# Zeros written during attention, late expert results added by VectorE, and a down product with stationary weights in a fused attention and two-stage mixture-of-experts kernel

### What does this kernel compute?

```python
def _attn_ref(q, k, v, centroids):            # q, k, v: 2 x 8 x 768 x 64, 16 centroids per head
    q_assign = np.argmax(np.einsum('bhsd,hcd->bhsc', q_n, c_n), axis=-1)   # normalised
    k_assign = np.argmax(np.einsum('bhsd,hcd->bhsc', k_n, c_n), axis=-1)
    mask = q_assign[:, :, :, None] == k_assign[:, :, None, :]
    scores = np.where(mask, scale * np.matmul(q, k.transpose(0, 1, 3, 2)), -1000000000.0)
    ...
    return np.matmul(attn, v)

def _moe_ref(x, w_gate, w_noise, noise, w1, w2):   # x: 1536 x 512, E = 8, F = 1024
    noisy_logits = x @ w_gate + np.log1p(np.exp(x @ w_noise)) * noise
    top2 = ...                                     # two experts per token, gates by softmax of the two
    h = np.maximum(x[mask] @ w1[e], 0.0)
    out[mask] += top2_w[mask, k, None] * (h @ w2[e])

def _moe2_ref(x, w_gate, w1, w2, capacity):        # one expert per token, capacity 384
    out[i] = gate_w[i] * y[expert_idx[i], pos[i]]
```

### Which lines change?

It has four parts.

- The zeros: two pieces of the token rows and one of the results go out in each of the seven turns of the attention loop, and 12 of what were 25 pieces are left for behind it (one piece is written twice).
- The down product of experts 0 to 6: 128 columns of w2 are stationary and the 416 columns of the hidden layer stream. The result comes out turned; VectorE copies it from PSUM, and TensorE transposes it back in 16 pieces per unit, from where VectorE copies it out as before. Expert 7 keeps the old product.
- The late results: VectorE scales and adds all twelve tiles in one instruction each, where ScalarE scaled and GpSimd added the first eight. There are 8 buffers in place of 4, and the gathers of the last groups wait until the row buffers that they share are free. The second half of the first weight of stage 2 is prepared on ScalarE after six tiles of early results, and not after twelve.
- In stage 2 the low parts of the second half of expert 1's first weights come after all scatters, where they stood between them.

```diff
-UNITS = (2 * N + E * (U - 1)) // U
-LEAST_UNITS = -(-2 * N // U)
+UNITS = 2 * N // U + E
+LEAST_UNITS = max(E, -(-2 * N // U))
-AHEAD = 4
+AHEAD = 8
...
-                blank(rows[0][0:UNITS * U], ROW_BLANK, r - 1)
+                blank(rows[0], ROW_BLANK, r - 1)
+                blank(rows[0], ROW_BLANK, r + HEADS // 2 - 3)
+                blank(hidden_out[-(-N // U) * U:], RESULT_BLANK, r - 1)
             load_v(HEADS - 1, 1)
             for target, size, pieces in (
-                    (rows[0][0:UNITS * U], ROW_BLANK, range(HEADS // 2 - 1, ROW_BLANKS)), (rows[1][0:SPARE * P], 4 * WIDE, range(SPARE // 4)),
-                    (hidden_out[-(-N // U) * U:], RESULT_BLANK, range(RESULT_BLANKS)),
+                    (rows[1][0:SPARE * P], 4 * WIDE, range(SPARE // 4)),
+                    (hidden_out[-(-N // U) * U:], RESULT_BLANK, range(HEADS // 2 - 1, RESULT_BLANKS)),
                     (out[SPARE * P:], 4 * DM, range(NT // 4))):
...
+            def copy_down(u, d):
+                dve.wait_ge(down_done, DB * u + d + 1)
+                if d > 1:
+                    dve.wait_ge(down_turned, (DB - 1) * u + d - 1)
+                dve.tensor_copy(turned_y[d % 2], bank(2 + d % 2, U)).then_inc(down_copied, 1)
+
+            def next_rows(u):
+                for b in range(UB):
+                    split_rows(u + 1, b)
+                    copy_down(u, b)
...
+            next_rows(0)
+            with dve.Fori(1, first) as u:
+                copy_rows(u, 0)
+                copy_rows(u, 1)
+                for f in range(FB):
+                    hidden(u, f)
+                    if f < 2:
+                        copy_rows(u, 2 + f)
+                next_rows(u)
...
+                        if g == 1:
+                            units = gp.value_load(meta[0:1, COUNT:COUNT + 1], min_val=LEAST_UNITS, max_val=UNITS)
+                            gp.wait_ge(st[0].tile_turned, UB * units + UB)
+                            gp.sem_inc(passed, 1)
                         for t in group:
                             need(gp, combined, t - AHEAD + 1)
-                            gather_results(gp, 1, t, x_first[:, t % AHEAD, :]).then_inc(gathered_late[t], 16)
-                        for t in group:
-                            gp.wait_ge(scaled_late, t + 1)
-                            gp.tensor_tensor(x_tiles[:, t, :], x_first[:, t % AHEAD, :], x_tiles[:, t, :], ALU.add
-                                             ).then_inc(combined, 1)
+                            gather_results(gp, 1, t, late_rows[t % AHEAD]).then_inc(gathered_late[t], 16)
...
                         for t in range(3 * p, 3 * p + 3):
                             scatter(t, 0)
-                        low_parts(1, 1, 1, PIECES // 2 + p, PIECES // 2 + p + 1)
+                    low_parts(1, 1, 1, PIECES // 2, PIECES)
...
                     for t in range(NT):
+                        if t == NT // 2:
+                            high_parts(1, 0, 0, (1, 1), free=units_done(upto, whole), start=PIECES // 2)
                         act.wait_ge(gathered[t], 16)
                         act.activation(x_tiles[:, t, :], x_tiles[:, t, :], ACT.Copy,
                                        scale=gates[:, 0, t:t + 1]).then_inc(scaled_early, 1)
-                    high_parts(1, 0, 0, (1, 1), free=units_done(upto, whole), start=PIECES // 2)
-                    for t in range(EARLY):
-                        act.wait_ge(gathered_late[t], 16)
-                        act.activation(x_first[:, t % AHEAD, :], x_first[:, t % AHEAD, :], ACT.Copy,
-                                       scale=gates[:, 1, t:t + 1]).then_inc(scaled_late, 1)
...
                     def combine(t):
-                        dve.wait_ge(combined, t)
+                        dve.wait_ge(scaled_early, t + 1)
                         dve.wait_ge(gathered_late[t], 16)
-                        dve.scalar_tensor_tensor(out=x_tiles[:, t, :], in0=x_first[:, t % AHEAD, :],
+                        dve.scalar_tensor_tensor(out=x_tiles[:, t, :], in0=late_rows[t % AHEAD],
                                                  scalar=gates[:, 1, t:t + 1], in1=x_tiles[:, t, :],
                                                  op0=ALU.mult, op1=ALU.add).then_inc(combined, 1)
+                    combine(0)
+                    combine(1)
                     for t in range(NT):
-                        if t >= NT - 2 * (NT - EARLY) + 2 and t < NT - 2:
+                        if t < NT - 2:
                             combine(t + 2)
                         low_turned(dve, z, t)
...
+                    def turned_down(u, d, e):
+                        second = half_place(0, e, 1)
+                        if d == 0:
+                            pe.wait_ge(w_low, PIECES * e + PIECES)
+                            pe.wait_ge(z.h_split, 2 * FB * u + 2 * FB + 2)
+                        o = bank(2 + d % 2, U)
+                        for f in range(FB):
+                            if d < 2 and f == FB - 1:
+                                pe.wait_ge(z.h_split, 2 * FB * u + 2 * FB + 4)
+                            at_f = second + f * DM + d * P
+                            hi, lo = arena[:, at_f:at_f + P], arena[:, at_f + DB * F:at_f + DB * F + P]
+                            pe.matmul(o, hi, unit_h(f, 0), start=(f == 0), stop=False)
+                            pe.matmul(o, hi, unit_h(f, 1), start=False, stop=False)
+                            mm = pe.matmul(o, lo, unit_h(f, 0), start=False, stop=(f == FB - 1))
+                        mm.then_inc(down_done, 1)
+
+                    def turn_down(u, d):
+                        pe.wait_ge(down_copied, DB * u + d + 1)
+                        if d == 0:
+                            pe.wait_ge(z.y_copied, UB * u + 2 * UB)
+                        for b in range(UB):
+                            mm = pe.transpose(bank(4 + b, DM)[0:R, d * P:(d + 1) * P], turned_y[d % 2][:, b * R:(b + 1) * R],
+                                              ident[:, :])
...
                             for b in range(UB):
                                 turn_rows(u + 1, b)
-                                unit_down(u, b, e)
+                                if e == E - 1:
+                                    unit_down(u, b, e)
+                                    continue
+                                turned_down(u, b, e)
+                                if b > 0:
+                                    turn_down(u, b - 1)
+                            if e < E - 1:
+                                turn_down(u, DB - 1)
```

More of the change, by code:

```diff
@@ L62 @@
 RESULT_BLANKS = (UNITS - -(-N // U)) * U * DM // P // RESULT_BLANK
-BLANKS = ROW_BLANKS + RESULT_BLANKS + SPARE // 4 + NT // 4 + 3
+assert ROW_BLANKS == HEADS - 3
+BLANKS = ROW_BLANKS + 1 + RESULT_BLANKS + SPARE // 4 + NT // 4 + 3
 GROUPS = 2
@@ L77, in build @@
     rows = [nc.dram_tensor(f"rows_by_slot_{s}", shape, F32, kind="Internal").ap()
-            for s, shape in enumerate(([(UNITS + 1) * U, DM], [TILES * P, WIDE]))]
+            for s, shape in enumerate(([UNITS * U, DM], [TILES * P, WIDE]))]
     token_rows = [nc.dram_tensor(f"rows_by_token_{s}", [1 + N, DM], F32, kind="Internal").ap() for s in range(2)]
@@ L143, in build @@
         share = shared[:, 4872:4872 + QT * 2 * E].rearrange("p (t e) -> p t e", t=QT)
-        x_first = shared[:, 3072:3072 + AHEAD * DM].rearrange("p (t d) -> p t d", t=AHEAD)
         spread = [shared[:, a:a + NT * P // 2].bitcast(BF16).rearrange("p (t n) -> p t n", t=NT) for a in (2048, 3648)]
@@ L150, in build @@
         unit_rows = [shared[:, j * DM:(j + 1) * DM] for j in range(UB)]
+        turned_y = [shared[:, 3072 + j * U:3072 + (j + 1) * U] for j in range(2)]
+        late_rows = [shared[:, 3072 + j * DM:3072 + (j + 1) * DM] for j in range(AHEAD - UB)] + unit_rows
         y_rows = [shared[:, (UB + j) * DM:(UB + j + 1) * DM] for j in range(2)]
@@ L276, in build @@
         second_landed = sem("second_landed")
+        down_done = sem("down_done")
+        down_copied = sem("down_copied")
+        down_turned = sem("down_turned")
         scaled_early = sem("scaled_early")
-        scaled_late = sem("scaled_late")
         combined = sem("combined")
@@ L459, in route @@
             link(dve.scalar_tensor_tensor(out=tall, in0=ramp[:, 0:NT].unsqueeze(1).to_broadcast(steps), scalar=stride,
-                                          in1=counts.unsqueeze(2).to_broadcast(steps), op0=ALU.mult, op1=ALU.is_lt))
+                                          in1=counts.unsqueeze(2).to_broadcast(steps), op0=ALU.mult,
+                                          op1=ALU.is_lt if s else ALU.is_le))
             link(dve.tensor_reduce(tile_n, tall, AX, ALU.add))
@@ L569, in first_lower @@
                                   arena[:, hi:hi + PIECE].bitcast(F32), ALU.subtract).then_inc(w_low, 1)
-            dve.sem_inc(z.y_copied, UB)
+            def copy_down(u, d):
[7 more added lines that the diff above has]
```

(31 more changed lines are left out.)

### What does the profiler show before the change?

How to read it: one execution, slowest core, us unless ns; L and a number is a source line. 1 busy time by engine, 2 the same in 40 slices (tenths; PEclk the granted TensorE clock), 3 DMA queues, 4 the chain that set the end, 5 groups by cost and what they waited for, 6 DMA issues and landing times.

```text
span 925.0 us, 15359 instructions
## 1 busy us (share of the span) xinstructions
PE 820.2 (89%) x4591; PEld 695.0 (75%) x4592; DVE 504.8 (55%) x951; ACT 373.8 (40%) x630; POOL 563.3 (61%) x381
## 2 busy tenths in 40 slices
PE   4899999999994199999999999999743889999994
PEld 4688888888884087979888797979532778888883
DVE  5888888888885363434343343425126444445551
ACT  3877778778772321312111111213344023443110
POOL 7576575765710678946354444538665877998474
PEclk9999999999997589999999999999867899999998
DMA  7643534345699977745444343447655756776322
GB/s 163 173 107 85 137 102 113 108 123 140 245 414 412 329 251 242 243 143 171 138 157 156 110 147 119 160 121 235 205 178 159 170 194 204 226 245 207 117 100 104
DMA packets 79354, 165.48 MB, mean 179 GB/s; under 512 B 28016, under 2 KB 28784, under 8 KB 78290
## 3 DMA queue, kind: packets, MB, share of 16 engines
q1 hardware_dynamic: 46146, 76.84, 27.1%
q10 hardware_dynamic: 26192, 65.54, 22.3%
q0 software_dynamic: 6976, 22.57, 7.7%
HBM read 107.86 MB, written 57.07 MB: 178 GB/s over the span
## 4 chain that ended last, share of the span: by engine, by line
PE 69%; DMA 8%; POOL 7%; SPq 4%; issue 4%; DVE 3%; ACT 3%; POOLq 0%; ACTq 0%; DVEq 0%
PE banks L1639 6%; PE banks L1637 6%; PE banks L1638 6%; PE banks L1675 5%; PE banks L1677 5%; PE banks L1676 5%; PE banks L1620 5%; PE banks L1621 5%; PE banks L1622 5%; PE banks L1440 4%; SPq L688 4%; PE banks L1462 3%; DMA raw_ring<-in_moe_w 3%; POOL arena L892 3%; PE banks L1463 3%
## 5 line engine op out<-in xcount | busy, mean ns | idle before, releaser
L892 POOL TENSOR_TENSOR arena<-raw_ring,arena 128x1024 fp32r<-128x1024 f32 x124 | 293.7, 2401 | 220.3 <-ACT arena L1103 219.8
L1103 ACT ACTIVATE arena<-raw_ring 128x1024 fp32r<-128x1024 f32 x128 | 133.6, 1058 | 392.7 <-POOL arena L892 139.2
L1276 DVE TENSOR_TENSOR arena<-banks,arena 128x384 fp32r<-128x384 f32 x192 | 99.1, 543 | 20.1 <-ACT arena L1032 20.1
L1270 DVE TENSOR_REDUCE top<-banks 128x1 f32<-128x768 f32 x96 | 91.1, 949 | 21.2 <-PE banks L1432 20.5
L1637 PE MATMUL banks<-arena 128*104 128x512 f32 x256 | 102.6, 401 | 0.0
L1675 PE MATMUL banks<-arena,split 128*128 x240 | 97.7, 407 | 5.2 <-DVE split L601 2.7
L1032 ACT ACTIVATE arena<-banks 128x384 fp32r<-128x384 f32 x192 | 84.9, 488 | 41.0 <-PE banks L1440 39.6
L1638 PE MATMUL banks<-arena 128*104 128x512 f32 x256 | 100.5, 392 | 0.0
L1677 PE MATMUL banks<-arena,split 128*128 x240 | 95.1, 396 | 0.0
L1676 PE MATMUL banks<-arena,split 128*128 x240 | 94.9, 395 | 0.0
L1049 ACT ACTIVATE tokens_and_shared<-banks,top 128x768 f32<-128x768 f32 x96 | 86.8, 904 | 15.2 <-DVE top L1270 14.8
(11 more groups left out here) (222 smaller groups left out, 1558.4 us busy)
## 6 DMA issues: line engine op xcount, KB each, us to landing
raw_ring<-in_moe_w ACTq DMA_DIRECT2D x125, 512.0 KB, 4.1
rows_by_slot<-arena SPq DMA_DIRECT2D x13, 960.0 KB
results_by_slot<-arena SPq DMA_DIRECT2D x11, 832.0 KB
raw_ring<-in_q SPq DMA_DIRECT2D x40, 192.0 KB, 3.6
raw_ring<-in_k SPq DMA_DIRECT2D x40, 192.0 KB, 3.9
results_by_slot<-tokens_and_shared SPq DMA_DIRECT2D x32, 208.0 KB
tokens_and_shared<-rows_by_slot SPq DMA_DIRECT2D x28, 208.0 KB
rows_by_slot<-arena SPq DMA_DIRECT2D x5, 1028.0 KB
```

Of the source, the lines that this page charges most:

```text
L892: gp.tensor_tensor(arena[:, lo:lo + PIECE], ring[:, slot * PIECE:(slot + 1) * PIECE], arena[:, hi:hi + PIECE].bitcast(F32), ALU.subtract). ...
L1103: act.activation(arena[:, hi:hi + PIECE], ring[:, slot * PIECE:(slot + 1) * PIECE], ACT.Copy).then_inc(w_high, 1)
```

### How fast was the old version?

| | |
|---|---|
| median of 3 runs | 929.22 us (926.3 to 931.22) |
| profiled execution | 926.72 us, its span 925.0 us |
| busy in the span | PE 820.2 us (89%), PEld 695.0, DVE 504.8, ACT 373.8, POOL 563.3 |

### What happened to the run time?

Run time went down by 2.7%.

The changed kernel takes 904.1 us, median of four runs (902.28 to 905.15), against 928.72 us for the kernel before beside it. The ratio is 0.9733 with a 95% interval of 0.9702 to 0.9763: 2.7% faster. Timed again in five rounds it took 906.28 us against 926.59, ratio 0.9776 (0.9752 to 0.9801). The forecast was 893 us, with 882 to 907 as its range.

A forecast was written before the change was run, and what follows sets the result against it. Three stretches, each with its own limit: TensorE never waiting in units, the first weight queued behind zeros, VectorE waiting for ScalarE after the units. 929 - 13 - 11 + 1 - 12 - 1 = 893 us, range 882 to 907.

The forecast's parts named there:

- Step 1: Unit loop: turned down product takes 21.8 us instead of 23.64, 1.8 to 1.9 us less per unit, 13 us for seven.
- the prediction's sum for a down product with all its transposes: Unit loop: 18.1 us of matmuls, 1.5 us of old and 1.8 us of new transpose groups.
- The failed term: Unit loop, turned product: the last transpose group waits for VectorE's copy, some 0.4 us per unit.
- Step 2: Between attention and first unit: 14 of 25 blanks moved into attention, weight lands before routing ends, about 11 us less.
- Step 3: Attention loop: it has DMA room for the zeros moved into it, charged 1 us.
- The way to end slower that the prediction named: Attention loop: zeros hold each next head back 5 us or more, 40 us or more over seven turns, 935 us.
- Step 4: End of units: VectorE adds tile 0 at once instead of standing 18.35 us; some 5 us come back, 12 us less.
- Step 5: Stage 2: scatters without weight pieces between them give another 1 us.
- The sum: Whole kernel: 929 - 13 - 11 + 1 - 12 - 1 = 893 us.

### Why was the prediction right in its range and wrong in one term?

**What made the kernel faster.** Two holes in TensorE's work became narrower. Between attention and the first unit, the first weight no longer waited behind zeros on the queue: the first up matmul came at 316.15 us and not at 327.44. With the zeros put back behind attention alone, the first gather went out 12.0 us later and the kernel took 917.41 us. At the end of the units, VectorE added the late results itself and no longer stood 18.35 us until ScalarE had scaled eight tiles: from the last copy of a unit to router 2 it took 25.53 us and not 38.89. With the old additions, their buffers and the old order on ScalarE put back this stretch took 34.60 us and the kernel 912.72. These two, less 5.8 us that the units lost, and 3.3 us gained in stage 2, are the 22.1 us between the spans.

**Step 1: the turned down product saves 13 us.** In seven of the eight units 416 columns of the hidden layer stream through stationary weights, and the result is transposed back. This step failed. The unit stretch grew from 335.59 to 341.41 us, and with the old down product put back alone it took 335.39 us; side by side the kernel took 906.28 us with the turned product and 899.43 with the old one. The work was sized rightly: the prediction's sum for a down product with all its transposes is 21.4 us without the wait at its end, and 21.3 to 21.4 us is what it took in a kernel that does the same work without that wait (it leaves out the last 128 columns of the result). The failed term is the wait, charged at 0.4 us. With it the part took 23.4 to 23.55 us, 2.1 us more and hardly less than the 23.63 of before: seven of them saved 1.2 us in all. The wait on VectorE's copy is itself 0.34 us, but it stands directly ahead of a loop's end and of two loads of loop bounds, and 1.29 to 1.52 us pass behind it in which TensorE has nothing to do (9.5 us in seven units); some 0.4 us of the 2.1 is in neither and was not traced further. With the wait gone, or with the transposes that need it moved into the next unit, nothing of this is left; so the loop's end is paid only where TensorE runs dry at a wait ahead of it. That the wait keeps what stands behind it from being made ready is the reading of this, not something that a trace shows.

The up products, which the prediction left at nothing, lost 7.0 us. Behind three of the seven ends TensorE ran at 1.2 GHz for 3.0 to 3.5 us in place of 2.4 (granted clock 0.50 to 0.52), which made these up products 1.5 to 1.7 us longer, 4.6 us in all; 1.0 us is a wait for VectorE in the last one, and the rest some 0.2 us in each. 7.0 - 1.2 gives the 5.8 us that the units lost. Taking the wait away gave back 16.1 us of the stretch: 15.0 at the seven ends and 4.6 of clock, less some 3.5 us by which the first two and the last up product were longer there (the first began at a granted clock of 0.50 to 0.63, the last waited 2.4 us for VectorE).

The Trainium skill, "Advanced Engine Details and Errata", section "Sequencer Loop", says that the sequencer reads instructions and pushes them into the engine's queue, and runs control instructions itself. That fits the runs as far as it goes: the same loop end costs nothing (0.98 us from the last product to the next, all of it transposes) where transposes that are ready stand in the queue, and 1.3 us where they wait. Its section "Control Flow Timing" gives some 51 ns for a branch and 108 ns for a compare with a branch; two or three of these, an estimate of 0.1 to 0.3 us, do not make the 1.3 us measured, and what fills the rest no run here shows.

**Step 2: with most of the zeros moved into attention, the first weight lands before routing ends, 11 us.** Right: GpSimd had its low parts of that weight ready at 300.8 us, ahead of the token indices at 304.72, and the first up matmul came 11.3 us earlier, of which 0.8 us came from indices that were ready earlier.

**Step 3: attention pays 1 us for the zeros.** It paid nothing. The indices were ready between 304.58 and 305.84 us in all kernels with the zeros in the loop, at 305.70 with the zeros put back behind it, and at 305.48 before. The way to end slower that the prediction named, each head held back by 5 us, did not happen.

**Step 4: the additions on VectorE give 12 us.** Right in size: from the last copy to router 2 it took 13.4 us less in one trace of the changed kernel and 11.3 us less in another, and 12.0 and 14.0 us less with the old down product beside the new additions. Putting the old additions back alone cost 7.0 to 9.1 us. In that kernel GpSimd's late gathers began 4.6 us ahead of the last copy and not 1.1 us as before, which may be why less was lost; this was not tested.

**Step 5: scatters without weight pieces between them give 1 us.** Not settled: stage 2 behind its first gather was 3.3 us shorter. GpSimd's last scatter ended 25.4 us behind the first gather and not 29.9. No run undid this part alone.

**The sum.** The prediction had 36 us and the spans show 22.1. The difference is nearly all in step 1 (18.8 us), against which steps 2 to 5 gave 5 us more than foreseen. The range held because it was wide enough, and in part by luck: without these 5 us the time would have come to some 909 us (an estimate from the medians), outside it.

### What carries over to other kernels?

A pace read from back-to-back matmuls gives the time of a product, not of the loop around it: ask what the engine's queue holds when the last wait of the loop body is reached. If the last thing in the body is a wait on another engine, work that is ready must stand behind it, or the end of the loop is paid in the open, and the clock may fall too. When a late step is moved into the next turn, look at what follows it on the DMA queue: with the last transposes moved, the stores held back the next load, and a wait of 9.1 us came in place of the 11.8 at the ends; the kernel took 897.43 us all the same, where the changed kernel took 906.28.

### What did the runs show of the hardware?

- The end of a runtime loop, with two loads of bounds, is followed by 1.29 to 1.52 us of idle TensorE where a wait on another engine stands right ahead of it, and by nothing that can be seen where eight or four small transposes that are ready stand there.
- Idle times of 0.34 and some 1.3 us at one place are enough for the granted clock to fall to half behind it, but not always: behind three of seven ends in each of two traces of the changed kernel, behind two and one in those with the zeros or the additions put back, and never with the old down product. With the zeros put back it fell behind a wait of 0.33 and an idle time of 1.29 us, and the same two left it at 1.00 elsewhere in that trace. In the execution with the transposes moved and waits of up to 2.6 us it stood lower as well for a short time (0.61 from 380 to 384 us); with neither wait it stayed at 1.00 behind every end.
- Two matmuls in a row with the same stationary operand are not cheaper: the profile lists 4704 weight loads for 4703 matmuls, and the period stays 0.19 us.
